# A prefix scan of 64 complex block totals: two levels (groups of four, sixteen groups) in place of six doubling rounds

## The diff under test

`scan` now goes in three steps. With groups of four blocks, three rounds multiply each block of a group by its predecessor, for all 16 groups at once (64 elements a partition and product). Then four rounds of doubling distance (1, 2, 4, 8 groups) scan the last block of each group. Last, the first three blocks of groups 1 to 15 are multiplied by the running product of the group before: four products of 90 elements a partition (15 groups x 3 blocks x 2, real and imaginary halves apart), one difference and one sum. The count of `scan_step` events is changed to fit (`NSCAN`).

```diff
--- before.py
+++ after.py
@@ -44,7 +44,9 @@
 NSC = 2
 NNORM = 7
 NPREP = 5 * 4 + 4 - 1
-NSCAN = 6 * 4 + 4 - 2
+NG = 16
+PG = NB // NG
+NSCAN = (PG - 1) * 4 + 4 * 4 + 6 + 4 - 2
 GU = PB * FG // UB
 LAG = 1
 
@@ -397,19 +399,44 @@
                 till(scan_step, g * NSCAN + done[0])
 
             till(taken, prep_turn(b, u, "tot") + 1)
-            for i in range(6):
+
+            def within(at, n):
+                return view(t, at, [[2 * NB, 2], [NB, 2], [PG, n]])
+
+            def again(r, at, n):
+                return view(t, r * 2 * NB + at, [[0, 2], [NB, 2], [PG, n]])
+
+            def one_of(r, at, n):
+                return view(t, r * 2 * NB + at, [[NB, 2], [PG, n]])
+
+            def held(x, n):
+                return view(x, 0, [[2 * n, 2], [n, 2], [1, n]])
+
+            def held_of(x, r, n):
+                return view(x, r * 2 * n, [[n, 2], [1, n]])
+
+            def chain(to, by, n):
+                times(within(to, n), again(0, by, n), again(1, by, n), held(scan1, n), held(scan2, n), one_of(0, to, n),
+                      one_of(1, to, n), held_of(scan1, 0, n), held_of(scan1, 1, n), held_of(scan2, 0, n),
+                      held_of(scan2, 1, n), None)
+
+            for k in range(1, PG):
+                chain(k, k - 1, NG)
+            for i in range(4):
                 d = 1 << i
-                n = NB - d
-
-                def both(x, at):
-                    return view(x, at, [[2 * NB, 2], [NB, 2], [1, n]])
-
-                def one_of(x, r, at):
-                    return view(x, r * 2 * NB + at, [[NB, 2], [1, n]])
-
-                times(both(t, d), view(t, 0, [[0, 2], [NB, 2], [1, n]]), view(t, 2 * NB, [[0, 2], [NB, 2], [1, n]]),
-                      both(scan1, 0), both(scan2, 0), one_of(t, 0, d), one_of(t, 1, d), one_of(scan1, 0, 0),
-                      one_of(scan1, 1, 0), one_of(scan2, 0, 0), one_of(scan2, 1, 0), scanned if i == 5 else None)
+                chain(PG - 1 + PG * d, PG - 1, NG - d)
+            rest = [[NB, 2], [PG, NG - 1], [1, PG - 1]]
+            size = 2 * (NG - 1) * (PG - 1)
+            packed_rest = [[size // 2, 2], [PG - 1, NG - 1], [1, PG - 1]]
+            for r in range(2):
+                for x, by in ((scan1, 0), (scan2, 1)):
+                    step(ops.tensor_mul(view(x, r * size, packed_rest), view(t, r * 2 * NB + PG, rest),
+                                        view(t, by * 2 * NB + PG - 1, [[NB, 2], [PG, NG - 1], [0, PG - 1]])))
+            till(scan_step, g * NSCAN + done[0])
+            step(ops.tensor_sub(view(t, PG, rest), view(scan1, 0, packed_rest), view(scan2, size, packed_rest)))
+            ops.tensor_add(view(t, 2 * NB + PG, rest), view(scan2, 0, packed_rest), view(scan1, size, packed_rest)
+                           ).then_inc(scanned, 1)
+            till(scan_step, g * NSCAN + done[0])
             till(scanned, g + 1)
             if half_of(u) == 1:
                 eng.sem_inc(scan_step, 3)
```

## What the kernel has to compute

```python
def _attn_ref(q, k, v, a_re, a_im):           # B, H, S, D = 4, 8, 768, 48
    mag = np.sqrt(a_re * a_re + a_im * a_im)
    scale = np.minimum(mag, 0.999) / (mag + 1e-06)
    a_re_n, a_im_n = (a_re * scale, a_im * scale)
...
    for t in range(S):
        ar, ai = (a_re_n[:, :, t, :, None], a_im_n[:, :, t, :, None])
        new_re = ar * S_re - ai * S_im
        new_im = ar * S_im + ai * S_re
        kv = np.einsum('bhd,bhe->bhde', k[:, :, t], v[:, :, t])
        S_re, S_im = (new_re + kv, new_im)
        y[:, :, t] = np.einsum('bhd,bhde->bhe', q[:, :, t], S_re)

def _moe_ref(x, w_in, w_out):                 # 3072 x 384, d_ff 2048
    h = x @ w_in
    g = np.maximum(h, 0.0) + np.log1p(np.exp(-np.abs(h)))
    return (g @ w_out).astype(np.float32)
...
# _moe2_ref: softmax gate over 8 experts, argmax, relu(x @ w1[e]) @ w2[e], times the gate
```

## Where the time went without the edit

| what | value |
|---|---|
| median of 3 runs | 1423.6 us (1422.31 to 1424.79) |
| profiled execution, its own time | 1422.64 us |
| its span in the trace | 1420.9 us |
| PE busy | 1220.1 us (86%) |
| DVE busy | 865.2 us (61%) |
| ACT busy | 668.3 us (47%) |
| POOL busy | 446.9 us (31%) |
| busy from 240 to 870 us (630 us) | PE 575.22, DVE 536.55, ACT 439.73, POOL 279.25 us |
| granted PE clock | 0.57 to 0.69 of full speed from 71 to 213 us, 0.97 from 240 to 870 us |

### Its profile

One profiled execution on the slowest core, in us unless ns is written; L12 is line 12 of the kernel. 1 busy time (PEld: TensorE's weight loads), 2 busy tenths in 40 slices (PEclk: granted clock), 3 DMA queues, 4 the chain that ended last, 5 costly groups with the idle time before them and its releaser, 6 DMA issues. The chain is left out here.

```text
span 1420.9 us, 29128 instructions
## 1 busy us (share of the span) xinstructions
PE 1220.1 (86%) x10365; PEld 852.1 (60%) x10366; DVE 865.2 (61%) x1497; ACT 668.3 (47%) x1233; POOL 446.9 (31%) x499
## 2 busy tenths in 40 slices
PE   0336867999899889889989999999669999999997
PEld 0226756767667667667667667777445555555554
DVE  6887888798888879888988976411332222222221
ACT  3455666676766766766767756533201111111110
POOL 2156247155155253362472460000011111111110
PEclk9866659999999999999999999999869999999999
DMA  3712121131321130122121120000368130100000
GB/s 81 231 36 51 45 46 46 22 76 27 73 50 46 35 80 18 50 67 48 47 65 33 35 46 21 2 20 12 122 225 329 33 115 30 35 27 31 19 18 2
DMA packets 124747, 85.09 MB, mean 60 GB/s; under 512 B 86056, under 2 KB 118902, under 8 KB 124240
## 3 DMA queue, kind: packets, MB, share of 16 engines
q1 hardware_dynamic: 120656, 74.00, 18.7%
q0 software_dynamic: 3968, 9.45, 2.1%
HBM read 70.63 MB, written 10.81 MB: 57 GB/s over the span
## 5 line engine op out<-in xcount | busy, mean ns | idle before, releaser
L976 PE MATMUL acc<-w_out_sb,gT 128*128 128x392 f32 x768 | 277.9, 500 | 0.0
L993 PE MATMUL ph<-xT,w_in_sb 128*128 128x256 f32 x1152 | 274.9, 387 | 0.2 <-DVE gT L1219 0.2
L1170 DVE TENSOR_TENSOR feat<-feat,decay 96x1536 f32<-96x1536 f32 x112 | 210.8, 1882 | 66.4 <-PE sc L902 58.8
L388 POOL TENSOR_TENSOR scan<-total 128x252 f32<-128x252 f32 (+2 forms) x90 | 95.1, 1057 | 445.9 <-ACT total L644 436.1
L993 PEld LDWEIGHTS ph<-xT,w_in_sb 128*128 128x128 f32 x1152 | 212.3, 191 | 32.5 <-issue 0.7
L1499 ACT ACTIVATE hid<-p 128x512 f32<-128x512 f32 x62 | 37.0, 597 | 343.1 <-PE pht L1549 248.0
L976 PEld LDWEIGHTS acc<-w_out_sb,gT 128*128 128x128 f32 x768 | 143.0, 193 | 79.0 <-issue 3.4
L1539 PE MATMUL p<-ring,xgT 128*128 x372 | 171.3, 597 | 1.9 <-DVE xgT L1671 1.0
L1560 PE MATMUL po<-ring,hidT 128*128 x496 | 165.2, 486 | 0.7 <-DVE hidT L1678 0.7
L1560 PEld LDWEIGHTS po<-ring,hidT 128*128 128x128 f32 x496 | 91.9, 190 | 58.9 <-issue 1.4
L680 ACT ACTIVATE mixed<-feat 96x768 f32<-96x768 f32 x80 | 70.3, 879 | 112.1 <-DVE feat L1170 111.6
(11 more groups left out here) (188 smaller groups left out, 1998.7 us busy)
## 6 DMA issues: line engine op xcount, KB each, us to landing
ring<-in_moe_w SPq DMA_DIRECT2D x16, 1536.0 KB, 12.3
ra<-in_a_re SPq DMA_DIRECT2D x32, 144.0 KB, 3.0
ra<-in_a_im SPq DMA_DIRECT2D x32, 144.0 KB, 3.0
rq<-in_q SPq DMA_DIRECT2D x32, 144.0 KB, 3.0
rk<-in_k SPq DMA_DIRECT2D x32, 144.0 KB, 3.0
rows<-in_q SPq DMA_DIRECT2D x64, 72.0 KB, 2.3
rows<-in_k SPq DMA_DIRECT2D x64, 72.0 KB, 2.3
vt<-in_v SPq DMA_DIRECT2D x64, 72.0 KB, 2.3
```

Of the source, the lines that this page charges most:

```text
L388: step(ops.tensor_mul(p1, x, pre))
L976: mm = pe.matmul(acc[t][:, 0:DM + NE], gT[:, par, f2 * TP + t * P:f2 * TP + (t + 1) * P], w_out_sb[:, 2 * j + f2, :], start=(j == 0 and f2 ...
L993: mm = pe.matmul(ph[par][:, f2 * TP:(f2 + 1) * TP], w_in_sb[:, kk, (2 * j + f2) * P:(2 * j + f2 + 1) * P], xT[:, kk, p * TP:(p + 1) * TP], ...
L1170: nc.vector.tensor_mul(both, both, factor).then_inc(updated, 1)
```

## Forecast, written ahead of the run

It took a DVE-paced stage, ended by the scan that PE, ACT and DVE wait for, as the bound. +2.3 us less 1.5 to 2.5 us regained was put at +0.2 us a scan, about +2 us over 13: 1425.5 us, range 1407 to 1443.

## On the chip

Run time went down by 0.81%.

The kernel with the two-level scan takes 1410.9 us (median of 5 runs, 1407.42 to 1414.11), against 1422.61 us for the kernel before on the same chip. The ratio is 0.9919, with a 95% interval of 0.9896 to 0.9942: faster by 11.7 us.

What follows compares the result with a forecast made beforehand.

Steps and rivals of the forecast that it cites:

- the sign: Whole kernel: about +2 us, so slower; chances faster 0.35, same 0.23, slower 0.42.
- the other side: Scans on POOL: each ends 1.2 us earlier if shorter instructions pair up, 1409 us; faster had chance 0.35.
- the tail behind DVE's last instruction: Scan's end on POOL: 19 small instructions left instead of 9, 6.4 us instead of 4.1 us, +2.3 us a scan.
- DVE's time regained: DVE beside the scan: smaller POOL work stretches DVE less, 1.5 to 2.5 us regained a scan.
- The sum: Each scan: later end against DVE regained gives +0.2 us, error 1 us either way; about +2 us over 13 scans.
- Instructions, not elements, are scarce there: POOL beside busy DVE: instructions took 1 to 2.2 us whatever their size, nearly one for each DVE instruction.
- The price per wait: PE's waits for POOL's scan: +0.2 us a scan over the 13 scans PE waits for, about +2 us.
- The first scan, on DVE: First scan, run on DVE at 0.3 us an instruction: stays near 7 us.

Runs made afterwards that it cites:

- none: Against the kernel before: totals get one round of four instructions over 8 positions, nothing else is done on POOL for the scan; 1375.62 us, ratio 0.9661.

## Afterwards

### Why the prediction was wrong on the sign

The main cause of the 11.7 us: POOL's instructions in the scan became smaller, and so they hold up DVE less in the stage where DVE works through the decay levels beside them. DVE's busy time in that stage fell from 303.2 to 275.1 us over 16 units, and the stage shrank from 319.2 to 303.9 us. With the scan's instructions moved to a buffer that nobody waits for, the two-level form was still 19 us faster than the doubling form (1383.35 to 1402.32 us), which shows this without any wait for the scan's end. The ten additional instructions gave part of it back, through a later end of the scan.

All runs in one table (medians, us; elements are those of one scan and partition; all but the kernels before and after leave out part of the scan or change its values):

| | 3852 or 3856 elements | 1704 elements |
|---|---|---|
| 24 instructions | 1423 (before) | 1389 |
| 34 instructions | 1462 | 1411 (after) |
| 24, nobody waits | 1402 | 1386 |
| 34, nobody waits | not run | 1383 |
| none | | 1376 |

- **The prediction called the result a draw, 1425.5 us and 2 us slower, with a range of 1407 to 1443 us.** The time lies in the range; the sign was wrong. The measured time is near the one that it gave for the other side, 1409 us, with scans that end 1.2 us earlier each. They became 0.6 us shorter each, so the nearness of that number is partly luck.
- **The step that failed: the tail behind DVE's last instruction.** The prediction took the first scan on POOL for all of them: about 15 instructions get through beside DVE's levels whatever their size, and the ten additional ones are left behind, 19 instead of 9, which makes each scan end 2.3 us later. In the first scan the traces show 19 for 9 and +1.8 us (6.1 for 4.3). Over all 15 scans the tail grew by only 0.5 us in the mean (0.7 to 1.2 us). The first scan starts 0.20 us before DVE's levels; the other 14 start 2 to 7 us before them, where a 64-element product takes 0.36 us, and 4 to 16 of the 34 instructions were over before the levels began (2 to 10 of the 24 before). When the levels ended, 24 to 34 of the 34 were over (17 to 24 of the 24). The trace of the kernel before had this to be read: its second scan, with six instructions over before the levels, started 3.9 us ahead of them.
- **DVE's time regained: right in busy time, too much as an earlier end.** The prediction had 1.5 to 2.5 us a scan. DVE's busy time in the level stages fell by 28.1 us, 1.9 us a scan, but the stage itself became only 1.0 us shorter a scan (2.6 us in the first unit), as DVE spent the rest of it waiting.
- **The sum.** 1.0 us regained and 0.5 us of tail make each scan 0.6 us shorter in the mean (24.4 to 23.8 us, before rounding 0.56), where the forecast had it 0.2 us longer; over 15 scans that is 8.3 of the 11.7 us. By the forecast's own terms, 2.3 less the middle of 1.5 to 2.5, it should have read +0.3 us a scan and +4 us in 13 waits, not +2 us.
- **"Instructions, not elements, are scarce there": half right.** Beside a busy DVE a POOL instruction does wait for DVE's, whatever its own size: one of 64 elements took 0.36 us alone and 1.88 us beside a level product of 1.78 us. But elements are not free. At 24 instructions, cutting the elements from 3852 to 1704 was worth 34 us (1423 to 1389). At 1704 elements, going from 24 to 34 instructions, and from six to eight dependent rounds, cost 22 us (1389 to 1411). Taken in this order the two steps add up to the change: -34 + 22 = -12 us. About half of the 34 us comes through DVE (1402 to 1386 where nobody waits, 16 us); the rest, by difference, through the scan's own end, as the mean scan lasted 18.7 instead of 24.4 us.
- **The price per wait: taken too simply.** It multiplied the shift of the scan's end by PE's 13 waits for it. PE's waits for POOL's scan scarcely moved (32.7 to 31.1 us). The time came out of DVE, which was busy 27.2 us less and waited 15.5 us more (4.8 for the scan's result, 10.7 for PE's scores), and it showed on PE as shorter waits elsewhere, for ACT's mixed copies (25.4 to 19.5 us) and for prefix (13.5 to 10.7 us). With nobody waiting for the long scan, less hold on DVE was worth 19 us all the same; the forecast had no term for time regained on DVE other than through the scan's end.
- **The first scan, on DVE, "near 7 us": right in the time, by luck in the price.** It took 7.1 us before and 6.7 us after (32.75 to 39.49). The forecast put 0.3 us on each instruction, which makes 10 us of 34; the smaller ones took about 0.2 us each.
- **Do the additional instructions cost by themselves?** Not in time: with nobody waiting, 34 instructions took 1383 us and 24 took 1386 us, with intervals that overlap, though DVE was busy 11.1 us longer beside the 34. They cost where the scan's end is waited for. At the larger size ten more, again with the two more rounds, cost 39 us (1423 to 1462), and PE waited 68.5 us for the scan in 14 waits. So the price of the ten is not a constant: it was 22 us at the smaller size.

The Trainium skill, "SBUF — State Buffer", section "SBUF: two separate sides", states that a DVE instruction with two SBUF inputs contends with a GpSimd instruction that reads SBUF for a shared pair of ports, and that the one that starts first holds the pair for its whole length while the other is fully blocked. The traces agree in both directions: a POOL instruction of 0.36 us takes 1.88 us beside a level product, and the level product takes 2.21 us instead of 1.75 us beside POOL's 224-element products. From such an exclusive hold both halves of this case follow: what POOL pays goes by the number of its instructions, what DVE pays by their length, added up.

What stays open: the share of the granted clock. In the unit where PE went on at 0.53 of full speed before and at 1.00 after, the kernel gained 3.5 of its 11.7 us (a unit of 55.9 us became one of 52.4), 0.9 us of it in the scan and 2.6 us behind the scan's end, and no run separates the clock's part. Nor was the stride of four elements that the two-level scan reads at tried apart from its size; POOL's 56-element products took 0.36 us with it, and 0.31 us without it in the kernel of 24 small instructions.

### What to carry to other kernels

Where GpSimd works beside a busy VectorE on tensors in SBUF, count two prices: the number of GpSimd instructions times the VectorE instruction that each may wait for, which moves the end of the GpSimd work, and the length of each GpSimd instruction, which is taken from VectorE. A rewrite that trades width for more instructions helps VectorE and hurts the chain on GpSimd; which one wins depends on who waits for whom, and moving the work to a buffer that nobody reads measures VectorE's loss by itself. Count them over several instances of the stage and not over the first alone: here the first scan met VectorE at once, and the 14 others had 2 to 7 us before it, in which short instructions ran at their own price. Here the best of both would be few and small instructions: 24 of them with the new element count ran at 1389 us, but that kernel leaves out part of the scan and only shows where the room is.

### What the runs showed of the hardware

- A POOL product of 64 elements a partition takes 0.36 us alone and up to 1.88 us when VectorE runs its 1536-element product; in the kernel with the doubling form on a buffer of its own, one of 4 elements took 1.59 us (0.20 us alone). So the wait is that for VectorE's instruction and has nothing to do with POOL's own size.
- VectorE pays too, by the size of POOL's instructions above all: with the same 1477 instructions it was busy 876.7 us beside the doubling form, 845.2 us beside the two-level form, 834.1 us beside 24 instructions with the elements of the two-level form, and 822.2 us with none of them.
- The scan's work unwaited, in its old form, took back more than half of what removing the wait and the work together could give (1402 us for 1376 us, from 1423 us).
